# Two pairs of frequency groups at a time: transform, inverse and mixing regrouped

### What is the reference?

```python
def _attn_ref(x, w_r, w_i, b_r, b_i):          # x: 2 x 3008 x 256
    X = np.fft.rfft(x, axis=1)
    Xr, Xi = (X.real.astype(np.float32), X.imag.astype(np.float32))
    Yr = Xr @ w_r - Xi @ w_i + b_r
    Yi = Xr @ w_i + Xi @ w_r + b_i
    lam = 0.01
    Yr = np.sign(Yr) * np.maximum(np.abs(Yr) - lam, 0.0)
    Yi = np.sign(Yi) * np.maximum(np.abs(Yi) - lam, 0.0)
    Y = Yr.astype(np.float64) + 1j * Yi.astype(np.float64)
    return np.fft.irfft(Y, n=x.shape[1], axis=1).astype(np.float32)

def _moe_ref(x, w_in, w_out, alpha):           # 6016 tokens
    h = x @ w_in
    g = np.maximum(h, 0.0) + alpha * np.minimum(h, 0.0)
    return (g @ w_out).astype(np.float32)
...
def _moe2_ref(x, w_in, w_out):
    h = x @ w_in
    beta = 1.0
    neg = h <= -beta
    pos = h >= beta
...
    g = np.where(pos, h, np.where(neg, 0.0, (h + beta) ** 2 / (4.0 * beta)))
...
    return (g @ w_out).astype(np.float32)
```

### Which lines change?

The step is now two pairs (a, b): forward(a), forward(b), the inverse of both pairs of the step before, mix(a), mix(b). Late tiles stand ahead of mix(a) and of mix(b). The inverse writes both pairs into one bank of 512 columns per half, ScalarE takes it with one instruction per half, and one store carries both pairs. `mix` ends with the sum product instead of having it in the middle, so VectorE adds the bias to the two parts first and the sum last. The threshold's buffers are doubled, the inverse's output has 2 slots of two pairs instead of 3 of one, and the matrices have 6 slots instead of 5. The amounts of products, and of the arithmetic on the other engines, are unchanged.

```diff
 
 FIRST_TILES = TILES_PER_BATCH + 1
-LATE_TILES = {2: 9, 3: 10, 4: 11, 5: 12, 6: 13, 7: 14, 8: 15}
+LATE_TILES = {1: (9, 10), 2: (11, 12), 3: (13, 14), 4: (15,)}
 LATE_STORES = {0: ((0, 1), (2, 1)), 1: ((4, 1), (6, 1)), 2: ((0, 2), (2, 2)), 3: ((4, 2), (6, 2)),
-               4: ((8, 0), (8, 1)), 5: ((8, 2), (10, 0)), 6: ((10, 1), (10, 2)), 7: ((12, 0), (12, 1)), 8: ((12, 2),),
-               9: ((14, 0), (14, 1), (14, 2))}
+               4: ((8, 0), (8, 1)), 5: ((8, 2), (10, 0)), 6: ((10, 1), (10, 2)), 7: ((12, 0),),
+               8: ((12, 1), (12, 2)), 9: ((14, 0), (14, 1), (14, 2))}
+
 
 X_SLOTS = TILES_PER_BATCH
 HALF_COLS = TILE_COLS // 2
...
-BANK_PAIRS = range(10, 21)
+BANK_PAIRS = range(10, 21, 2)
 FF = 2048
 FC = FF // P
 LAM = 0.01
 STEPS = BATCH * GROUPS
 PAIRS = STEPS // 2
-SLOTS = 3
+DOUBLES = PAIRS // 2
+SLOTS = 2
...
-TOKEN_PAIRS = {16: 0, 18: 1, 19: 2, 21: 3}
+TOKEN_STEPS = {7: 0, 8: 1, 9: 2, 10: 3}
...
-GC_SLOTS = 5
+GC_SLOTS = 6
...
-        v_sb = [sb(f"v_sb{i}", [P, 2, D], scope=fft) for i in range(SLOTS)]
+        v_sb = [sb(f"v_sb{i}", [P, 4, D], scope=fft) for i in range(SLOTS)]
+        y_over = [sb(f"y_over{i}", [P, 2, D], scope=fft) for i in range(MIX_SLOTS)]
+        y_first = [sb(f"y_first{i}", [P, 2, D], scope=fft) for i in range(MIX_SLOTS)]
+        y_part = sb("y_part", [P, 2, D], scope=fft)
+        y_out = [sb(f"y_out{i}", [P, 2, D], scope=fft) for i in range(MIX_SLOTS)]
...
-            def store_pair(p):
-                sp.wait_ge(v_ready, 2 * p + 2)
-                sp.dma_start(vz_pairs[p, :, :, :], v_sb[p % SLOTS][:, :, :]).then_inc(v_stored[p % SLOTS], 16)
+            def store_double(h):
+                sp.wait_ge(v_ready, 2 * h + 2)
+                sp.dma_start(vz_doubles[h, :, :, :], v_sb[h % SLOTS][:, :, :]).then_inc(v_stored[h % SLOTS], 16)
...
-                if p >= 2:
-                    store_pair(p - 2)
+                if p % 2 and p >= 3:
+                    store_double((p - 3) // 2)
                 if p in RAW_PAIRS:
                     load_weights(RAW_PAIRS.index(p))
                 if p == 13:
                     for i in range(SLOTS):
-                        sp.wait_ge(v_stored[i], 16 * (PAIRS // 2 // SLOTS))
+                        sp.wait_ge(v_stored[i], 16 * (DOUBLES // 2 // SLOTS))
                     load_u(0)
                     load_u(1)
-            for p in range(PAIRS - 2, PAIRS):
-                store_pair(p)
+            store_double(DOUBLES - 1)
...
-                if p:
-                    act.wait_ge(y_ready, p)
-                act.activation(y_over[:, :, :], y_sum(p), ACT.Relu, bias=neg_lam[:, 0:1])\
+                if p >= MIX_SLOTS:
+                    act.wait_ge(y_ready, p - 1)
+                act.activation(y_over[p % MIX_SLOTS][:, :, :], y_sum(p), ACT.Relu, bias=neg_lam[:, 0:1])\
                    .then_inc(y_over_ready, 1)
 
-            def take_v(p):
-                act.wait_ge(inv_done, p + 1)
-                if p >= SLOTS:
-                    act.wait_ge(v_stored[p % SLOTS], 16 * (p // SLOTS))
+            def take_v(h):
+                act.wait_ge(inv_done, 2 * h + 2)
+                if h >= SLOTS:
+                    act.wait_ge(v_stored[h % SLOTS], 16 * (h // SLOTS))
                 for g in range(2):
-                    act.activation(v_sb[p % SLOTS][:, g, :], v_bank[g][:, 0:D], ACT.Copy).then_inc(v_ready, 1)
+                    act.activation(v_sb[h % SLOTS][:, g:4:2, :], v_bank[g][:, :].rearrange("p (t d) -> p t d", t=2),
+                                   ACT.Copy).then_inc(v_ready, 1)
...
@@ -855,41 +859,48 @@
                 cols = columns_of(g // FP)
                 act.activation(partial[:, cols], c11_bank[:, cols], ACT.Copy).then_inc(p1_left, 1)
 
-            for p in range(PAIRS):
-                split_x(p)
-                for t, part in LATE_STORES.get(p, ()):
+            for h in range(DOUBLES):
+                a, b = 2 * h, 2 * h + 1
+                if h == 8:
+                    side_copy(0, 0, r[0])
+                if h == 9:
+                    side_copy(0, 1, r[2])
+                split_x(a)
+                for t, part in LATE_STORES.get(a, ()):
                     store_a(act, t, part)
-                for s in (2 * p, 2 * p + 1):
+                if h == 8:
+                    side_hi(0, 0, B11)
+                if h == 10:
+                    side_hi(0, 2, B22)
+                if h == 11:
+                    side_hi(0, 3, B21)
+                split_x(b)
+                split_sum(a)
+                if h:
+                    take_v(h - 1)
+                split_sum(b)
+                for t in LATE_TILES.get(h, ())[0:1]:
+                    copy_a(t, late_bank[0])
+                if h == 9:
+                    turned_hi(0, 1, T1, r[1])
+                if h == 10:
+                    turned_hi(0, 2, T2, r[0])
+                for s in (2 * a, 2 * a + 1):
                     weights_hi(s)
-                if p == 17:
-                    side_hi(0, 0, B11)
-                if p == 20:
-                    turned_hi(0, 1, T1, r[1])
-                split_sum(p)
-                if p == 21:
-                    turned_hi(0, 2, T2, r[0])
-                if p == 22:
+                over(a)
+                for t, part in LATE_STORES.get(b, ()):
+                    store_a(act, t, part)
+                for t in LATE_TILES.get(h, ())[1:2]:
+                    copy_a(t, late_bank[0])
+                if h == 10:
                     turned_hi(0, 3, T3, r[2])
-                if p == PAIRS - 1:
-                    take_p1(0)
-                    over(p - 1)
-                if p >= 2:
-                    take_v(p - 2)
-                if 0 < p < PAIRS - 1:
-                    over(p - 1)
-                if p in LATE_TILES:
-                    copy_a(LATE_TILES[p], late_bank[0])
-
-                if p == 16:
-                    side_copy(0, 0, r[0])
-                if p == 18:
-                    side_copy(0, 1, r[2])
-                if p == 19:
-                    side_hi(0, 2, B22)
-                if p == 21:
-                    side_hi(0, 3, B21)
-                if p == 23:
+                if h == 11:
                     turned_hi(0, 4, T4, r[1])
+                for s in (2 * b, 2 * b + 1):
+                    weights_hi(s)
+                if h < DOUBLES - 1:
+                    over(b)
+            take_p1(0)
...
-                dve.wait_ge(sum_done, p + 1)
+                dve.wait_ge(parts_done, p + 1)
                 if p:
                     dve.wait_ge(y_sum_ready, p)
                 else:
                     dve.wait_ge(bias_in, 16)
-                dve.tensor_tensor(y_part[:, :, :], sum_bank[:, 0:D].unsqueeze(1).broadcast_to([P, 2, D]),
+                dve.tensor_tensor(y_part[:, :, :], parts_bank[:, :].rearrange("p (r d) -> p r d", r=2),
                                   bias_sb[:, :].rearrange("p (r d) -> p r d", r=2), ALU.add).then_inc(y_part_ready, 1)
 
-            def add_parts(p):
+            def add_sum(p):
                 dve.wait_ge(mix_done, p + 1)
                 dve.wait_ge(y_part_ready, p + 1)
-                if p:
-                    dve.wait_ge(y_ready, p)
+                if p >= MIX_SLOTS:
+                    dve.wait_ge(y_ready, p - 1)
                 if p == BANK_PAIRS.start:
                     dve.wait_ge(a_left, TILES)
-                dve.tensor_tensor(y_sum(p), parts_bank[:, :].rearrange("p (r d) -> p r d", r=2), y_part[:, :, :],
+                dve.tensor_tensor(y_sum(p), sum_bank[:, 0:D].unsqueeze(1).broadcast_to([P, 2, D]), y_part[:, :, :],
                                   ALU.add).then_inc(y_sum_ready, 1)
...
-            for p in range(PAIRS):
-                split_x(p)
-                sum_x(p)
-                if p:
-                    add_bias(p - 1)
-                    add_parts(p - 1)
-                split_sum(p)
-
-                if p == 17:
+            for h in range(DOUBLES):
+                a, b = 2 * h, 2 * h + 1
+                split_x(a)
+                sum_x(a)
+                if h == 8:
                     side_lo(0, 1, B11)
-                if p == 20:
-                    side_t3(0)
-                if p == 22:
-                    side_t4(0)
-                if p:
-                    shrink(p - 1)
-                if p in LATE_TILES:
-                    copy_a(LATE_TILES[p], late_bank[1])
-                if p == 18:
+                if h == 9:
                     side_t1(0)
-                if p == 19:
+                if h == 10:
                     side_t2(0)
                     side_lo(0, 2, B22)
-                if p == 21:
+                if h == 11:
                     side_lo(0, 3, B21)
-                if p == 3:
+                split_x(b)
+                sum_x(b)
+                split_sum(a)
+                for t in LATE_TILES.get(h, ())[0:1]:
+                    copy_a(t, late_bank[1])
+                if h == 10:
```

(150 more changed lines are left out.)

### Where does the old version spend its time?

The page is one execution under the profiler, slowest core; times in us unless marked ns, Lnnn a source line. Parts: engine busy times, 40 slices in busy tenths (PEclk is TensorE's granted clock), DMA queues, the critical chain, the costliest instruction groups (busy, mean ns, idle before and its releaser), DMA issues.

```text
span 1157.1 us, 16674 instructions
## 1 busy us (share of the span) xinstructions
PE 1147.0 (99%) x5574; PEld 942.9 (81%) x5574; DVE 836.3 (72%) x1229; ACT 809.2 (70%) x1461; POOL 660.2 (57%) x564
## 2 busy tenths in 40 slices
PE   8999999999999999999999999999999999999998
PEld 3778888888888888888888888888888888888887
DVE  4777867777777777777677677777777777786765
ACT  3557767667666666676677677787777787777775
POOL 0027646666666666665557566566565575575543
PEclk9999999999999999999999999999999999999999
DMA  8989320320220220221043410100200001000000
GB/s 314 385 271 292 102 69 1 107 79 28 99 88 28 97 89 28 94 92 55 0 152 130 172 55 1 54 19 1 72 1 37 36 1 36 36 1 1 36 1 36
DMA packets 44692, 92.50 MB, mean 80 GB/s; under 512 B 4672, under 2 KB 24128, under 8 KB 43840
## 3 DMA queue, kind: packets, MB, share of 16 engines
q1 hardware_dynamic: 42032, 81.50, 20.6%
q10 hardware_dynamic: 2576, 9.95, 2.2%
HBM read 55.00 MB, written 36.44 MB: 79 GB/s over the span
## 4 chain that ended last, share of the span: by engine, by line
PE 97%; DMA 1%; DVE 0%; SPq 0%; issue 0%; ACT 0%; ACTq 0%; DVEq 0%
PE bank L1476 45%; PE bank L1384 40%; PE bank L1343 4%; PE bank L1368 3%; PE bank L1358 2%; PE bank L1323 2%; DMA x_sb<-x 1%; PE bank L1308 1%; DMA zt<-slots_scratch 0%; DMA slots_scratch<-a_sb 0%; SPq L434 0%; SPq L397 0%; DVE xt_lo L1018 0%; DVE y_first L1050 0%; DVE a_sb L998 0%
## 5 line engine op out<-in xcount | busy, mean ns | idle before, releaser
L636 POOL TENSOR_TENSOR g_lo<-g_sb,g_hi 128x500 fp32r<-128x500 f32 (+1 forms) x382 | 482.5, 1274 | 372.7 <-ACT g_hi L924 371.8
L1476 PE MATMUL bank<-g_hi,w_out_lo 128*128 128x500 f32 (+1 forms) x768 | 298.9, 389 | 0.0
L1476 PE MATMUL bank<-g_hi,w_out_hi 128*128 128x500 f32 (+1 forms) x768 | 298.6, 389 | 0.0
L924 ACT ACTIVATE g_hi<-g_sb 128x500 fp32r<-128x500 f32 (+1 forms) x384 | 235.8, 614 | 42.8 <-DVE g_sb L1169 28.6
L1384 PE MATMUL bank<-xc_hi,w_in_hi 128*128 128x500 f32 (+1 forms) x672 | 264.2, 393 | 0.0
L1384 PE MATMUL bank<-xc_hi,w_in_lo 128*128 128x500 f32 (+1 forms) x672 | 262.2, 390 | 0.0
L1384 PE MATMUL bank<-xc_lo,w_in_hi 128*128 128x500 f32 (+1 forms) x672 | 262.1, 390 | 0.0
L1476 PE MATMUL bank<-g_lo,w_out_hi 128*128 128x500 f32 (+1 forms) x768 | 237.4, 390 | 0.0
L1476 PEld LDWEIGHTS bank<-g_hi,w_out_lo 128*128 128x128 f32 x768 | 144.4, 188 | 30.7
L1476 PEld LDWEIGHTS bank<-g_hi,w_out_hi 128*128 128x128 f32 x768 | 144.3, 188 | 30.7
L1476 PEld LDWEIGHTS bank<-g_lo,w_out_hi 128*128 128x128 f32 x768 | 144.2, 188 | 30.0
(11 more groups left out here) (94 smaller groups left out, 1420.8 us busy)
## 6 DMA issues: line engine op xcount, KB each, us to landing
ut<-inverse_scratch SPq DMA_DIRECT2D x12, 576.0 KB, 6.4
gc<-group_consts SPq DMA_DIRECT2D x24, 256.0 KB, 5.2
slots_scratch<-a_sb ACTq DMA_DIRECT2D x24, 256.0 KB, 5.8
inverse_scratch<-v_sb SPq DMA_DIRECT2D x24, 256.0 KB, 4.4
zt<-slots_scratch SPq DMA_DIRECT2D x21, 256.0 KB, 5.4
x_sb<-x SPq DMA_DIRECT2D x10, 512.0 KB, 8.5
prep_raw<-wpack SPq DMA_DIRECT2D x16, 256.0 KB, 2.6
x_scratch<-y_tile SPq DMA_DIRECT2D x8, 500.0 KB, 3.2
```

What stands on the lines that cost most here:

```text
L636: pool.tensor_tensor(g_lo[kind][:, cols], g_sb[n % 3][:, cols], g_hi[kind][:, cols].bitcast(f32), ALU.subtract)\
L924: act.activation(g_hi[kind][:, cols], g_sb[n % 3][:, cols], ACT.Copy).then_inc(hi_ready, 1)
L1476: last = pe.matmul(acc_bank[k][c][:, columns_of(q)], w[:, fp, upper * D + c * P:upper * D + (c + 1) * P], g_part[kind][:, columns_of(q)], ...
```

### How fast was the old version?

| | before |
|---|---|
| median of 3 runs | 1158.53 us (1158.32 to 1891.34) |
| the profiled execution | 1159.12 us, its span 1157.1 us |
| PE busy | 1147.0 us (99%) |
| PEld, weight loads | 942.9 us (81%) |
| DVE busy | 836.3 us (72%) |
| ACT busy | 809.2 us (70%) |
| POOL busy | 660.2 us (57%) |
| chain that ended last: PE, DMA | 97%, 1% |
| of it in mix (L1343), inverse (L1358), forward (L1323) | 4%, 2%, 2% |

### What was expected?

The prediction took TensorE to bound the stage and summed 5 - 2 - 1 - 1 - 0.5 as about 1 us gained, 1157.5 us. It predicted 1157.3 us, range 1152.0 to 1162.0.

### Did it help?

Run time went up by 0.94%.

The kernel after takes 1170.43 us (median of 5 runs, 1168.62 to 1171.2), the kernel before 1158.32 us (median of 5). The ratio is 1.0094, with a 95% interval of 1.0083 to 1.0105: 12.1 us slower, outside the range of 1152 to 1162 us and on the other side of the forecast, though within 2% of the kernel before. The profiled execution after took 1170.43 us, its span is 1168.4 us. The execution of the kernel before that took 1891.34 us was disturbed and is left out of the ratio.

What follows compares the result with a forecast made beforehand.

Steps and rivals of the forecast that it cites:

- a late sum product: In mix(a), sum_lo(a) 0.3 to 0.4 us late in about eight of twelve steps: 3 us lost at most, likelier 2.
- the first step: Same late sum product in the first step, which has no inverse to hide it: 1 us lost.
- late stores: First stage's last stores go out after the fifth step's threshold; forward(12) should wait 1 us more for its values.
- the tokens: The tokens' first load may cost 0.5 us.
- The sum itself: Total of the gain and losses: 5 - 2 - 1 - 1 - 0.5, given as about 1 us gained, 1157.5 us.
- the turns between kinds of products: On TensorE, a pair loses about 0.4 us at its turns; halving them gains at most 0.2 a pair, 5 us.
- the way to the other side: Program-ordered ScalarE-VectorE chain stretches each step 0.8 us instead of 0.35, loads 3 us late: 1164 us; no own chance given.

Runs made afterwards that it cites:

- the kernel with the three edits: The kernel after with GpSimd's weight sums made ahead, y of pairs 11 and 13 in PSUM, and T4 ahead in the last step: 1161.19 us, ratio 1.0021.

### Why was the prediction wrong?

The prediction said 1157.3 us, a microsecond gained; the kernel takes 1170.43 us against 1158.32, 12.1 us lost. A step below is two pairs of frequency groups, numbered 0 to 11; its second pair is pair b. The step that failed is the list of losses: 2 us for a late sum product, 1 for the first step, 1 for late stores and 0.5 for the tokens. It has no term for the way of the second pair's mixed values y through VectorE and ScalarE to the inverse, and no term for the other work in these engines' queues. There the runs showed 7.1 us, in the steps around 92 and 126 us, and 3.3 us in the last step.

**The main cause.** With two pairs a step, the second pair's mixing ends right where the next step begins, and its bias, sum, threshold and output must all be done within the two forwards and one inverse that follow, 3 us (4.4 where tokens are made in between), instead of an inverse, a forward and a mixing, 4.3 us, before. In that stretch ScalarE now has the high parts of the feed-forward weights in front of the second pair's threshold. Twice, in the steps around 92 and 126 us, it stood there 2.2 and 2.7 us, because the high parts of two blocks of w_in now fall into one step and GpSimd needs 3.9 us between them (low part of w_in 2.1 us, then four sums). TensorE waited 2.35 and 1.52 us for y, and around 98 us its clock fell to 1.2 GHz on top. With GpSimd making the sums one block ahead and nothing else changed the kernel took 1164.44 us, 6.0 us of the 12.1 less. With GpSimd left alone and the weights put behind the threshold on ScalarE it took 1165.85 us. So it is the wait's place in ScalarE's order, not the amount of work on any engine, whose busy times differ by less than 5 us between the kernels.

**The second part.** The change leaves one PSUM bank for two live sums, so the second pair's sum moved to SBUF. VectorE's threshold then reads two operands from SBUF and takes up to 2.19 us instead of 0.69 while GpSimd works; it ends 0.55 us after GpSimd's instruction does. In three other steps it took 1.10 to 1.55 us and TensorE did not wait for it, so by itself it costs little, and it hurts where it adds to ScalarE's delay. With the sums of pairs 11 and 13 in a free PSUM bank it took 0.69 us in the middle of a GpSimd instruction of 2.08, its step was 2.8 us shorter, and the kernel took 1167.65 us (1165.53 to 1169.31). The Trainium skill's page "GPSIMD Engine Reference", section "Key points", says that GpSimd "Shares its SBUF interfaces with VectorE — contention with DVE instructions in a 2-port perf mode or with two SBUF inputs." By that rule this instruction suffers and the one with a PSUM operand doesn't, and the trace agrees: 2.19 against 0.69 us. The kernel before with its odd sums in SBUF took 1158.51 us, no change, since its thresholds hardly met a long GpSimd instruction.

**The third part.** In the last step VectorE's making of T4, an operand of the two layers' first products, came behind the first pair's sum, and so behind the whole of that pair's mixing, while TensorE needed it straight after that mixing. TensorE waited 1.79 us, and its clock was at half speed for about 3 us soon after that. With T4 moved ahead the kernel took 1167.19 us, 3.2 us less.

With all three removed it took 1161.19 us, ratio 1.0021 [1.0012, 1.003] to the kernel before.

Step by step through the prediction:

- *The sum itself.* 5 - 2 - 1 - 1 - 0.5 is 0.5 us gained, not about 1. It changes nothing in what follows.
- *No visible waits in TensorE's steps, so only the turns between kinds of products can be gained, at most 0.2 us a pair, 5 us in all.* Right, as far as a steady step shows it: two forwards and two inverses together became 0.15 us shorter for two pairs, and the mixings would be 0.23 shorter without the late product. That is 0.19 us a pair. The division was partly luck: the 0.2 us between inverse and forward was a difference of two blocks of unlike products, not a measured gap.
- *The sum product of the first mixing comes 0.3 to 0.4 us late in steps without a late tile.* Right: it came 0.30 us late (0.42 us instead of 0.12 after the product before it), and the product behind it another 0.10 later. The step of two pairs took 8.62 us against 8.60. Gain and loss, 0.38 and 0.40 us, cancel there.
- *The first step loses 1 us.* The wait is right, 1.14 us for the split sum. But by the start of the third step, with the same work behind both kernels, only 0.6 us of loss is left, and 0.1 in the kernel with the three edits.
- *The first stage's last stores make forward(12) wait 1 us more.* Wrong: it did not wait for its values at all. Forward(13) waited 0.77 us for its matrices instead, which the sync queue issued behind the loads of the stored values, after it had waited 11.7 us for those stores. The tokens' first load cost nothing.
- *As the way to the other side: the chain between ScalarE and VectorE, ordered by program, stretches each step by 0.8 us, 1164 us.* It named the right engines, as a rival outside the sum, and failed in its size and its form. The chain did decide the outcome, but not in each step. Steps 2 to 5, 8 and 9 were as long as before within 0.2 us, and steps 7, 10 and 11 lost 4.1, 3.0 and 3.3 us. The prediction followed the pair's own work from engine to engine and left out the side work in the same queues: the weights on ScalarE, with their need of GpSimd, and T4 on VectorE. It also read the move of the sums to SBUF in the diff without asking who else used SBUF then, and gave no price to a clock that falls when TensorE idles.

What stays open: the 2.6 us that remain with the three edits. The traces say where they lie, not all of why. Against a kernel before with its odd sums in SBUF (1158.51 us, the same time as the kernel before), whose trace is free of longer waits in this stage, the kernel with the three edits has a span 2.9 us longer. Step 6 is 1.2 us longer, 0.92 of it TensorE's wait for the matrices of forward(13). The step around 122 us is 0.6 us longer, with two side operations ahead of the second pair's split on VectorE. Step 5 is 0.2 longer and the last one 0.3, with a wait of 0.26 for y, and 0.2 come in the first products of the layers. Another 0.6 us lie behind the last product of the kernel, where the program was not changed: from its start to the end of the span are 4.86 to 4.88 us in each trace of the new order, and 4.29 in both of the old. Why is not shown. No run changed the order of the loads or the place of the matrices.

The cost of the clock can be read off once: in the trace with the sums of pairs 11 and 13 in PSUM TensorE waits 1.78 us for T4 as in the kernel after, the clock stays full, and the last step takes 16.28 us instead of 17.79, so the low clock costs 1.5 us there. Around 98 us it is only worked out: the 2.8 us saved in that step by the PSUM bank, less 1.5 us of shorter instruction, so about 1.3 us.

### What carries over to other kernels?

When steps are merged so that a producer stands closer to its consumer, list everything else in the same in-order queues between the two, with what each item itself waits for: one side instruction that waits for a slow third engine becomes a wait of the bottleneck engine. The slack that a software pipeline has is used by such side work, and it couldn't be seen in the busy shares here. A buffer that moves from PSUM to SBUF to make room should be checked against what GpSimd does at that time.

### What did the runs show of the hardware?

- A VectorE instruction with two SBUF operands (128x512, 0.69 us alone) took 2.18 us when it started 0.44 us into a GpSimd instruction of 2.08 us: it finished 0.55 us after that. The other five that met a longer GpSimd instruction in the kernel after ended 0.54 to 0.56 us behind its end too, so the length goes by what is left of GpSimd's instruction. GpSimd's next instruction, 0.45 us otherwise, then took 0.90. The delay reaches both ways.
- TensorE's clock fell to half (1.2 GHz) after idle stretches of 2.35 us (followed by the low clock until about 100.6 us) and of 1.79 us, and it stayed full in step 10 after waits of 1.52 and 0.86 us. Of four traces with the wait of 1.78 or 1.79 us for T4 it fell in three, and stayed full in the one with the sums of pairs 11 and 13 in PSUM. So the length of the idle stretch alone doesn't decide it. In the four runs in which the first stretch shrank to 0.83 us or less the clock stayed full there.
- Turns between kinds of products cost TensorE little: two forwards, two inverses and two mixings in a row instead of six blocks apart save 0.38 us of 8.60 (an estimate, with the 0.40 us of the late product taken off the measured 8.62).
